# Linear attention and two networks on one core: the attention runs half a batch ahead of the first network

## The chip, the cores and the metric

The kernel runs on one core of a Trainium2 chip. The metric is the device time of one execution in microseconds. TensorE (PE) multiplies matrices, VectorE (DVE) and ScalarE (ACT) work elementwise and can read TensorE's results, GpSimd (POOL) works elementwise on SBUF, and SyncE (SP) issues most of the transfers. Each engine takes its instructions in the order in which they are written; engines wait for each other by semaphores alone.

## What is computed

For 4 batches, 8 heads, 768 steps and a head size of 48, with a decay `alpha` per step:

```python
for t in range(S):
    state = alpha[:, :, t, :, None] * state + np.einsum('bhd,bhe->bhde', k[:, :, t], v[:, :, t])
    y[:, :, t] = np.einsum('bhd,bhde->bhe', q[:, :, t], state)
```

The heads side by side are rows `x` of 384 channels. The first network mixes each row with the one before it, in two ways:

```python
xk = mu_k * x + (1.0 - mu_k) * x_prev
xr = mu_r * x + (1.0 - mu_r) * x_prev
k = np.maximum(xk @ w_k, 0.0)                        # 384 to 1,024
x2 = (k * k @ w_v) / (1.0 + np.exp(-(xr @ w_r)))     # 1,024 to 384
```

The second network takes x2 through `w_in` (384 to 1,024), a Relu, a convolution over three steps, a sigmoid gate and `w_out` (1,024 to 384).

## The kernel before

A batch's attention is cut into six chunks of 128 steps. For each chunk, VectorE runs two scans along time and a product (`keys`), GpSimd makes the decayed queries and pads the values (`queries`), TensorE multiplies queries and keys (`scores`, the step called A1), VectorE masks the result (`probs_keep`), and TensorE makes the update of the state and the outputs (`outputs`, the step A2). ScalarE copies the outputs in nine pieces to `xT`, where channels lie on partitions (`xT_copy`), copies the transposed keys (`knat_copy`) and adds up how far the decays lie out of range (`excess`). VectorE carries the state on (`state_step`).

The first network works on halves of a batch, 384 steps each. X m (`part`, `mixed`, `mix_low`) makes a mixed input of 128 channels by half a batch and splits it into a rounded part and a difference, so that three fast products give nearly the precision of a full one (`split_products`). X 0 to 5 belong to the first half, X 6 to 11 to the second; of each six the first three are for R, the others for K. R t, K t and V t are tiles of TensorE (`tile`): 9 products each for R and K, 24 for V; R 0 to 2, K 0 to 7 and V 0 to 2 belong to the first half. ScalarE reads R with a sigmoid and K with a Relu. VectorE squares K's tiles (`squares`), GpSimd makes the differences, and V 0 and V 3 need the squares of their half one by one. VectorE multiplies V with the sigmoids (`gated_values`), and ScalarE's queue stores the result to x2 in HBM.

All engines walk one list of such steps, each doing its own part of a step. The list `FIRST_ORDER` is run first: the attention of batch 0 and its X. Then a loop of three passes runs `ORDER`: the first network of batch b - 1 with the attention and the X of batch b between its tiles. Last comes `LAST`, the first network of batch 3 alone, with the first two steps of the second network (H 0, H 1) in it, and with the splitting of `w_in` (`second`), x2 (`x_high`, `x_low`) and `w_out` between its K tiles (`SECOND_STEPS`). The second network follows.

Inputs of chunks (`raw`, `vraw`) lie in two buffers by turns. All transfers that SP issues stand in one queue in order: chunks 0 and 1, all parts of the weights, chunk 2 and so on. The weights land in buffers that the first network uses later (`LAND`); `w_high` copies them rounded on ScalarE, `w_low` makes the differences on GpSimd, both at the A2 steps of `FIRST_ORDER`. ScalarE waits there for one semaphore that counts all the weights' transfers:

```python
if moe is None and kind == "A2":
    if n == 0:
        act.wait_ge(w_landed, 16 * len(LAND))
    for m in WEIGHT_STEPS[n]:
        w_high(m)
```

Of the kernel before, what the change touches and what calls it, by code (L numbers as in the profile page):

```python
# [22 lines left out]
ORDER = ([("R", t) for t in range(6)]  # L23
# [5 lines left out]
ATTENTION = ("A1", "A2", "X")  # L29
# [5 lines left out]
TILES = [step for step in ORDER if step[0] not in ATTENTION]  # L35
# [19 lines left out]
LAST = [step for step in ORDER if step[0] not in ATTENTION and step not in (("V", 4), ("V", 5))]  # L55
LAST += [("H", 0), ("V", 4), ("H", 1), ("V", 5)]
# [14 lines left out]
def build(nc, qka, v, mu, w_k, w_v, w_r, w_in, w_out, conv, plain, out, x2_dram, x_general):  # L71
# [3 lines left out]
    def hold(eng, sem, b, per, off):  # L75

        if isinstance(b, int):
# [22 lines left out]
    def network(tag, attends, in_range, x_attended=None):  # L100
# [5 lines left out]
        with every:  # L106
# [82 lines left out]

            used[0] = 0  # L190
# [25 lines left out]
            def tile_bank(kind, n):  # L216
# [3 lines left out]
            flat = [t[:, :] for t in (*mix[2:NMIX - 1], relu[3], *sq)]  # L220
            LAND = ([(wk, 2, 0, TW, mix[0][:, :]), (wk, 2, TW, TW, mix[1][:, :])]
                    + [(wv, g, 0, DM, flat[g]) for g in range(NMIX - 3)]
                    + [(wr, g, 0, DM, relu[g][:, :]) for g in range(GD)]
                    + [(wk, 0, 0, FF, rs[:, 0:FF]), (wk, 1, 0, FF, rs[:, FF:2 * FF]),
                       (wk, 2, S, FF - S, rs[:, 2 * FF:2 * FF + FF - S])]
                    + [(wv, g, 0, DM, flat[g]) for g in range(NMIX - 3, GF)])
            IN_MIX = NMIX - 1
            SRC = {id(wr): w_r, id(wk): w_k, id(wv): w_v}

            consts = sem("consts")  # L230
            raw_in = [attention(f"raw_in{i}") for i in range(2)]
            v_in = [attention(f"v_in{i}") for i in range(2)]
            w_landed = sem("w_landed")
# [78 lines left out]
            def _(sp):  # L312
                def load(b, c):

                    i = c % 2
# [9 lines left out]
                def weights():  # L325
                    sp.dma_start(mus[:, :, :], mu).then_inc(mu_in, 16)
                    for parts, g, at, width, dst in LAND:
                        sp.dma_start(dst, SRC[id(parts)][g, :, at:at + width]).then_inc(w_landed, 16)

# [6 lines left out]
                if attends:  # L336
                    for c in range(NC):
                        if c < 2:
# [7 lines left out]
                else:  # L346
                    weights()
# [20 lines left out]
                sp.wait_ge(tile_done, NT * B + 6)  # L368
# [18 lines left out]
            def _(pool):  # L387
# [19 lines left out]
                def w_low(n):  # L407
                    parts, g, at, width, src = LAND[n]
                    pool.wait_ge(w_hi_done, n + 1)
                    nc.gpsimd.tensor_tensor(parts[1][:, g, at:at + width], src,  # L410
                                            parts[0][:, g, at:at + width].bitcast(f32),
                                            ALU.subtract).then_inc(w_lo_done, 1)

                def queries(b, c):
                    i = c % 2
                    hold(pool, decay_done, b, NC, c + 1)
                    hold(pool, v_in[i], b, 48, 16 * (c // 2 + 1))
                    hold(pool, y_done, b, NC, c - 1)
                    nc.gpsimd.tensor_tensor(qd[i][:, :, 1:GAP], raw[i][:, 0, :, 0:CH], qd[i][:, :, 1:GAP],  # L419
# [3 lines left out]
                    nc.gpsimd.tensor_tensor(vpad[i][:, :, 0, 0:D], vraw[i][:, :, 0:D], wide_ones, ALU.mult)  # L423
                    hold(pool, excess_done, b, 2 * NC, 2 * c + 2)
                    nc.gpsimd.tensor_tensor(vpad[i][:, :, 1, D:PE2], vraw[i][:, :, D:PE2], wide_ones,
# [10 lines left out]
                def run(b, moe):  # L436
# [676 lines left out]
```

## Time and profile before

| what | us |
|---|---|
| median of 3 runs | 660.78 (659.35 to 661.62) |
| the profiled execution | 660.29 |
| its span, first to last instruction | 658.7 |
| busy in the span: TensorE, VectorE, ScalarE, GpSimd | 582.7, 491.8, 313.7, 192.7 |

A span of 658.7 us with TensorE busy for 582.7 leaves 76 us in which it stands still. Where they lie is seen by stage, not from the sums.

### The profile page before, as it was taken

To read this page: it belongs to the slowest core of one execution; us is meant where nothing else is said; L and a number is where in the kernel's file an instruction comes from. 1 tells how busy PE (TensorE), PEld (TensorE's weight loads), DVE (VectorE), ACT (ScalarE), POOL (GpSimd) and SP (SyncE) were. 2 spreads that over 40 slices of the span, in tenths; PEclk is the share of its full clock that TensorE was granted. 3 is DMA by queue.
4 is the path that set the end of the run, shared out by engine and by line. 5 is a ranking of instruction groups with operands and counts; after the bars stand their busy time and mean duration, and the time that the engine had idled before them with its cause. 6 is when DMAs were issued, how large, how long until landed. Compare 5 with 4: busy or idle time off the path is not lost.

```text
span 658.7 us, 10955 instructions
## 1 busy us (share of the span) xinstructions
PE 582.7 (88%) x3690; PEld 565.6 (86%) x3690; DVE 491.8 (75%) x676; ACT 313.7 (48%) x680; POOL 192.7 (29%) x203
## 2 busy tenths in 40 slices
PE   1576689897999898999998998989999999999994
PEld 1466589797998897998898997979999999999993
DVE  6589989989669889669889545675767766767662
ACT  1556736442356342356342330334656656656551
POOL 3376535345235345234355222330000000000000
PEclk9888989999999899999899998989999999999997
DMA  7934323532124422124300140320101101002002
GB/s 133 273 70 77 60 37 67 91 61 49 54 45 82 71 60 48 60 48 79 65 24 0 49 168 13 108 97 25 54 20 72 38 37 73 0 1 73 1 0 76
DMA packets 44729, 40.43 MB, mean 61 GB/s; under 512 B 2833, under 2 KB 42513, under 8 KB 44689
## 3 DMA queue, kind: packets, MB, share of 16 engines
q1 hardware_dynamic: 41232, 35.22, 23.6%
q10 hardware_dynamic: 3456, 4.72, 1.9%
q8 instruction: 20, 0.33, 0.2%
q14 instruction: 21, 0.16, 0.1%
HBM read 30.49 MB, written 9.44 MB: 61 GB/s over the span
## 4 chain that ended last, share of the span: by engine, by line
PE 31%; DVE 29%; issue 16%; ACT 11%; POOL 2%; DVEq 1%; DMA 0%; POOLq 0%; ACTq 0%
PE ps_mm L90 7%; PE ps_mm L91 7%; PE ps_mm L92 7%; DVE cv L773 5%; DVE gate L781 5%; DVE cv L776 4%; ACT cv L544 4%; DVE sq L738 4%; ACT gate L550 4%; PE ps_y L903 2%; ACT h L536 2%; DVE after L680 2%; POOL sqs L452 2%; PE ps_y L905 2%; PE ps_y L904 2%
## 5 line engine op out<-in xcount | busy, mean ns | idle before, releaser
L485 ACT ACTIVATE xT<-ps_y 32x128 f32<-32x128 f32 (+2 forms) x216 | 58.1, 269 | 95.5 <-PE ps_y L905 93.3
L452 POOL TENSOR_TENSOR sqs<-sq,sqs 128x384 fp32r<-128x384 f32 x64 | 74.5, 1165 | 70.3 <-DVE sqs L742 46.5
L90 PE MATMUL ps_mm<-sqs,wv 128*128 128x384 f32 x192 | 67.5, 352 | 6.2 <-POOL sqs L452 6.2
L90 PE MATMUL ps_mm<-xm_k,wk 128*128 128x384 f32 x192 | 66.6, 347 | 0.0
L91 PE MATMUL ps_mm<-sqs,wv 128*128 128x384 f32 x192 | 65.6, 342 | 0.0
L92 PE MATMUL ps_mm<-sqs,wv 128*128 128x384 f32 x192 | 65.5, 341 | 0.0
L92 PE MATMUL ps_mm<-xm_k,wk 128*128 128x384 f32 x192 | 64.5, 336 | 0.0
L91 PE MATMUL ps_mm<-xm_k,wk 128*128 128x384 f32 x192 | 64.5, 336 | 0.0
L738 DVE TENSOR_TENSOR sq<-relu 128x384 f32<-128x384 f32 x64 | 49.4, 772 | 14.5 <-ACT relu L603 14.2
L903 PE MATMUL ps_y<-qd,state 112*96 112x128 f32 x160 | 37.3, 320 | 25.9 <-DVE probs L696 18.4
L603 ACT ACTIVATE relu<-ps_mm 128x384 f32<-128x384 f32 x64 | 31.2, 490 | 58.6 <-PE ps_mm L92 54.4
L550 ACT ACTIVATE gate<-cv 128x768 f32<-128x768 f32 x32 | 27.1, 847 | 61.6 <-DVE cv L776 56.3
L419 POOL TENSOR_TENSOR qd<-raw,qd 112x512 f32<-112x512 f32 x24 | 28.6, 1194 | 92.4 <-DVE qd L689 89.2
L786 DVE TENSOR_TENSOR gs<-gate,gs 128x768 fp32r<-128x768 f32 x32 | 30.7, 959 | 29.8 <-ACT gs L555 29.8
L903 PEld LDWEIGHTS ps_y<-qd,state 112*96 112x96 f32 x160 | 25.9, 194 | 28.7 <-DVE probs L696 17.4
L742 DVE CAST sqs<-sq 128x384 fp32r<-128x384 f32 x64 | 48.4, 756 | 2.5
L725 DVE SCALAR_TENSOR_TENSOR mix<-xT,mus,mix 128x384 f32<-128x384 f32 x48 | 36.5, 761 | 16.8 <-ACT mix L494 16.7
L781 DVE TENSOR_TENSOR gate<-gate,h 128x768 f32<-128x768 f32 x32 | 30.6, 957 | 19.8 <-ACT gate L550 19.4
L90 PEld LDWEIGHTS ps_mm<-sqs,wv 128*128 128x128 f32 x192 | 37.1, 193 | 8.5 <-POOL sqs L452 8.4
L876 PE MATMUL ps_scores<-qd,kd 48*128 48x128 f32 x384 | 28.8, 290 | 17.0 <-POOL qd L419 14.6
L876 PEld LDWEIGHTS ps_scores<-qd,kd 48*128 48x128 f32 x384 | 24.3, 193 | 22.4 <-issue 21.6
L773 DVE SCALAR_TENSOR_TENSOR cv<-h,cw,cv 128x768 f32<-128x768 f32 x32 | 32.6, 1019 | 14.3 <-ACT cv L544 14.3
(141 smaller groups left out, 1706.5 us busy)
## 6 DMA issues: line engine op xcount, KB each, us to landing
raw<-in_qka SPq DMA_DIRECT2D x48, 288.0 KB, 5.4
vraw<-in_v SPq DMA_DIRECT2D x24, 192.0 KB, 2.4
x_scratch<-rs ACTq DMA_DIRECT2D x24, 192.0 KB, 1.8
x<-x_scratch SPq DMA_DIRECT2D x12, 384.0 KB, 4.1
out_y<-ys SPq DMA_DIRECT2D x24, 192.0 KB, 2.0
stage<-in_w_in SPq DMA_DIRECT2D x3, 512.0 KB, 4.2
stage<-in_w_out SPq DMA_DIRECT2D x8, 192.0 KB, 3.3
rs<-in_w_k SPq DMA_DIRECT2D x2, 512.0 KB, 8.9
```

Of the source, the lines that this page charges most:

```text
L90: nc.tensor.matmul(out_ap, w_hi, x_hi, start=first, stop=False)
L91: nc.tensor.matmul(out_ap, w_hi, x_lo, start=False, stop=False)
L92: return nc.tensor.matmul(out_ap, w_lo, x_hi, start=False, stop=last)
L452: nc.gpsimd.tensor_tensor(sqs[1][:, n % GF, :], sq[n % 2][:, :], sqs[0][:, n % GF, :].bitcast(f32), ALU.subtract).then_inc(sq_lo, 1)
L485: last = nc.scalar.activation(xT[q0:q0 + rows, g, 1 + c * CH:1 + (c + 1) * CH], ps_y[r0:r0 + rows, p * CH:(p + 1) * CH], ACT.Copy)
L550: nc.scalar.activation(gate[i % 2][:, :], cv[i % 2][:, :], ACT.Sigmoid).then_inc(gate_done, 1)
L738: nc.vector.tensor_tensor(sq[n % 2][:, :], relu[n % 4][:, :], relu[n % 4][:, :], ALU.mult).then_inc(sq_done, 1)
L742: nc.vector.tensor_copy(sqs[0][:, n % GF, :], sq[n % 2][:, :]).then_inc(sq_hi, 1)
L773: nc.vector.scalar_tensor_tensor(c[:, :], hf[:, 1:1 + S], cw[:, 1, f:f + 1], c[:, :], ALU.mult, ALU.add).then_inc(conv1, 1)
L781: nc.vector.tensor_tensor(gate[i % 2][:, :], gate[i % 2][:, :], h[i % 3][:, 1:1 + S], ALU.mult).then_inc(prod_done, 1)
L876: last = nc.tensor.matmul(ps_scores[:, a * NP + p, :], kd[i][rows, p, :], qd[i][rows, p, 1:GAP], start=True, stop=True)
L903: nc.tensor.matmul(y, state[i][:, p, :], qd[i][:, p, 1:GAP], start=True, stop=False)
```

## The change

The lists are cut in two. `FRONT` is the first half of the network of a batch with the attention chunks 3 to 5 of the same batch and X 6 to 11; `BACK` is the second half of that network with chunks 0 to 2 of the next batch and its X 0 to 5. The kernel runs `START` (chunks 0 to 2 and X 0 to 5 of batch 0) and `FRONT`, then three passes of `BACK` and `FRONT`, then `LAST`, which is now the second half of batch 3 alone. `batch` and `later` tell which batch's network a step belongs to, for the counts of the semaphores. A step S stores the last tile of a half.

Inputs of chunks have three buffers, and a load waits for the chunk two before it rather than one. SP queues chunks 0 and 1, `w_r`, chunk 2, `w_k`, `w_v`, then chunk 3. Each of the three weight matrices has a semaphore. `w_r` is split at A2 0, `w_k` at A2 1, `w_v` at R 0, R 1, R 2 and K 0 of the first `FRONT`; there TensorE waits at R 0, K 0 and V 0 for the differences. The second network's weights are split at K 9, 10, 12 and 13 of `LAST` instead of K 4, 7, 9 and 12, and SP loads them without waiting for the R tiles.

```diff
-ORDER = ([("R", t) for t in range(6)]
-         + [("A1", 0), ("K", 0), ("K", 1), ("A2", 0), ("K", 2), ("K", 3), ("A1", 1), ("K", 4), ("K", 5),
-            ("A2", 1), ("K", 6), ("A1", 2), ("K", 7), ("A2", 2), ("V", 0), ("X", 0), ("X", 1), ("A1", 3),
...
-FIRST_ORDER = ([(kind, c) for c in range(NC - 2) for kind in ("A1", "A2")]
-               + [("A1", 4), ("X", 0), ("X", 1), ("X", 2), ("A2", 4), ("A1", 5), ("X", 3), ("X", 4), ("X", 5), ("A2", 5)]
-               + [("X", m) for m in range(6, 12)])
...
+FRONT = [("R", 0), ("A1", 3), ("R", 1), ("R", 2), ("A2", 3), ("K", 0), ("K", 1), ("A1", 4),
+         ("K", 2), ("K", 3), ("A2", 4), ("K", 4), ("K", 5), ("A1", 5), ("K", 6), ("K", 7), ("A2", 5), ("V", 0),
+         ("X", 6), ("X", 7), ("V", 1), ("X", 8), ("X", 9), ("V", 2), ("X", 10), ("X", 11), ("S", 2)]
+BACK = [("R", 3), ("R", 4), ("R", 5), ("K", 8), ("A1", 0), ("K", 9), ("K", 10), ("A2", 0), ("K", 11), ("A1", 1),
+        ("K", 12), ("K", 13), ("A2", 1), ("K", 14), ("A1", 2), ("K", 15), ("V", 3), ("A2", 2), ("X", 0), ("V", 4),
+        ("X", 1), ("X", 2), ("X", 3), ("V", 5), ("X", 4), ("X", 5), ("S", 5)]
+ORDER = FRONT + BACK
+
+START = [(kind, c) for c in range(NC // 2) for kind in ("A1", "A2")] + [("X", m) for m in range(6)]
...
-WEIGHT_STEPS = [(0, 1, 2, 3), (4, 5, 6), (7, 8, 9), (10, 11), (12, 13, 14, 15), ()]
...
-SECOND_STEPS = {4: 0, 7: 1, 9: 2, 12: 3}
...
+WEIGHT_STEPS = {("A2", 0): (0, 1, 2), ("A2", 1): (3, 4, 5), ("R", 0): (6, 7), ("R", 1): (8, 9), ("R", 2): (10, 11),
+                ("K", 0): (12, 13)}
+WEIGHTS_FOR = {("R", 0): GD, ("K", 0): 2 * GD, ("V", 0): 2 * GD + GF, ("X", 6): 2 * GD + GF}
+
+SECOND_STEPS = {9: 0, 10: 1, 12: 2, 13: 3}
...
+LAST = [step for step in BACK if step[0] in "RKVS" and step not in (("V", 4), ("V", 5), ("S", 5))]
+LAST += [("H", 0), ("V", 4), ("H", 1), ("V", 5), ("S", 5)]
...
+    def later(b):
+
+        return b + 1 if isinstance(b, int) else (b, 1)
+
+    def batch(b, kind, n):
+
+        half = n // GF if kind == "K" else n // GD
+        return B if b is None else b if half else later(b)
...
-                raw = [sb(f"raw{i}", [ROWS, 3, NP, GAP]) for i in range(2)]
-                vraw = [sb(f"vraw{i}", [P, NP, PE2]) for i in range(2)]
+                raw = [sb(f"raw{i}", [ROWS, 3, NP, GAP]) for i in range(3)]
+                vraw = [sb(f"vraw{i}", [P, NP, PE2]) for i in range(3)]
...
-                    hold(sp, kd_done, b, NC, c - 1)
-                    hold(sp, vpad_done, b, NC, c - 1)
+                    i = c % 3
+
+                    hold(sp, kd_done, b, NC, c - 2)
+                    hold(sp, vpad_done, b, NC, c - 2)
...
-                    hold(sp, y_done, b, NC, c - 1)
+                    hold(sp, y_done, b, NC, c - 2)
...
                         if c == 1:
-                            weights()
+                            sp.dma_start(mus[:, :, :], mu).then_inc(mu_in, 16)
+                            weights(wr)
+                        if c == 2:
+                            weights(wk)
+                            weights(wv)
...
-                sp.wait_ge(tile_done, NT * B + 6)
...
+                    if n in (0, GD, 2 * GD):
+                        act.wait_ge(w_landed[GROUP[id(parts)]], 16 * (GF if parts is wv else GD))
...
+                        if first:
+                            for m in WEIGHT_STEPS.get((kind, n), ()):
+                                w_high(m)
...
+                    if isinstance(b, int) and m == 6:
+                        dve.wait_ge(w_lo_done, WEIGHTS_FOR["X", m])
...
+                    if isinstance(moe, int) and n == 0:
+                        dve.wait_ge(w_lo_done, 2 * GD + 2)
...
+                    dve.wait_ge(tile_done, NT * B + PLACE["R", 5] + 1)
...
+                        if first and kind in "RKV" and (kind, n) in WEIGHTS_FOR:
+                            pe.wait_ge(w_lo_done, WEIGHTS_FOR[kind, n])
...
-                run(0, None)
-                pe.wait_ge(w_lo_done, len(LAND))
+                run(0, START + FRONT)
                 with pe.Fori(1, B) as b:
-                    run(b, b)
-                run(None, B)
+                    run(b, BACK + FRONT)
+                run(None, LAST)
```

At the head of each pass, before the first step of its list, VectorE runs `keys(b, 0)` and GpSimd `queries(b, 0)`, in both kernels; further chunks' keys come at the A1 step before theirs.

## Rows read from the trace of the kernel before

**Rows 1.** Busy time by stage: start, first pass, third, last network's parts, second network.
```profile
core 0: us, PE busy (x) PEld busy (x) DVE busy (x) ACT busy (x) POOL busy (x), PEclk, DMA share, GB/s
0.00:73.70 73.70, 39.29 (x292) 36.11 (x293) 57.24 (x83) 36.47 (x97) 40.59 (x50) 0.88 0.66 134
73.70:179.20 105.50, 92.41 (x638) 88.56 (x637) 91.41 (x139) 50.53 (x133) 47.08 (x47) 0.97 0.28 57
...
277.30:375.50 98.20, 92.16 (x637) 88.85 (x635) 81.72 (x123) 44.96 (x118) 41.94 (x42) 0.97 0.21 44
375.50:435.80 60.30, 54.46 (x296) 52.48 (x296) 34.28 (x47) 16.31 (x33) 21.14 (x23) 0.97 0.31 105
435.80:451.60 15.80, 15.80 (x86) 15.80 (x85) 10.76 (x16) 5.43 (x8) 0.00 (x0) 0.91 0.08 26
451.60:658.70 207.10, 196.47 (x1119) 195.08 (x1118) 134.74 (x146) 114.99 (x173) 0.00 (x0) 0.98 0.10 36
```

**Rows 2.** Timeline of TensorE, third pass: start, length, operation, idle time before it.
```profile
286.86 1.16 PE L876 MATMUL ps_scores<-qd,kd 48*128 48x128 f32 x16
...
314.15 0.46 PE L903 MATMUL ps_y<-qd,state 112*96 112x128 f32 x2 [2.29 <-DVE probs L696]
...
322.75 1.16 PE L876 MATMUL ps_scores<-qd,kd 48*128 48x128 f32 x16
...
336.03 0.34 PE L90 MATMUL ps_mm<-xm_k,wk 128*128 128x384 f32 x1
```

**Rows 3.** Timeline of VectorE, third pass.
```profile
288.08 1.37 DVE L696 COPY_PREDICATED probs<-causal,ps_scores 128x1024 f32<-128x1024 int32 x1 [4.90 <-issue]
...
305.74 0.54 DVE L738 TENSOR_TENSOR sq<-relu 128x384 f32<-128x384 f32 x1
...
310.00 0.71 DVE L709 TENSOR_TENSOR grown<-ps_update,state 48x192 f32<-48x192 f32 x2
```

**Rows 4.** Timeline of GpSimd, third pass.
```profile
283.43 1.10 POOL L419 TENSOR_TENSOR qd<-raw,qd 112x512 f32<-112x512 f32 x1 [3.31 <-DVE qd L689]
...
319.77 1.19 POOL L452 TENSOR_TENSOR sqs<-sq,sqs 128x384 fp32r<-128x384 f32 x1
```

**Rows 5.** Timeline of ScalarE, start.
```profile
25.63 0.94 ACT L517 ACTIVATE wk<-mix 128x384 fp32r<-128x384 f32 x2 [5.80 <-DMA sq<-in_w_v]
...
51.18 2.00 ACT L517 ACTIVATE wk<-rs 128x1024 fp32r<-128x1024 f32 x2
...
73.99 2.52 ACT L485 ACTIVATE xT<-ps_y 96x128 f32<-96x128 f32 x9 [2.30 <-PE ps_y L905]
76.54 3.15 ACT L494 ACTIVATE mix<-xT,omm 128x384 f32<-128x384 f32 x6
```

**Rows 6.** Timeline of TensorE, start and first pass.
```profile
30.46 1.78 PE L893 MATMUL ps_update<-vraw,knat 128*112 128x96 f32 x8 [5.88 <-issue]
...
82.83 0.44 PE L90 MATMUL ps_mm<-xm_r,wr 128*128 128x384 f32 x1 [4.16 <-POOL xm_r L433]
```

**Rows 7.** Timeline of VectorE, start.
```profile
29.53 1.65 DVE L680 TENSOR_TENSOR_SCAN after<-raw,starts 112x516 f32<-112x516 f32 x1 [7.24 <-DMA raw<-in_qka]
...
52.72 5.54 DVE L715 TENSOR_TENSOR state<-grown,after 48x192 f32<-48x192 f32 x2
```

**Rows 8.** Transfer rate, first 60 us in 40 slices of 1.5 us.
```profile
GB/s 0 0 0 172 161 146 191 127 145 148 380 398 401 424 406 390 250 151 146 185 131 106 3 0 11 0 5 179 198 141 13 67 164 205 88 1 0 11 117 156
```

**Rows 9.** Timeline of GpSimd, start.
```profile
52.95 4.73 POOL L410 TENSOR_TENSOR wk<-rs,wk 128x1024 fp32r<-128x1024 f32 x2
```

**Rows 10.** Groups of instructions: busy in all, mean ns of one, idle before.
```profile
L738 DVE TENSOR_TENSOR sq<-relu 128x384 f32<-128x384 f32 x64 | 49.4, 772 | 14.5 <-ACT relu L603 14.2
...
L725 DVE SCALAR_TENSOR_TENSOR mix<-xT,mus,mix 128x384 f32<-128x384 f32 x48 | 36.5, 761 | 16.8 <-ACT mix L494 16.7
```

**Rows 11.** Timeline of VectorE, second half of the last first network.
```profile
418.14 0.69 DVE L759 CAST wi<-stage 128x1024 fp32r<-128x1024 f32 x1
...
420.71 0.55 DVE L738 TENSOR_TENSOR sq<-relu 128x384 f32<-128x384 f32 x1
...
432.66 1.03 DVE L742 CAST sqs<-sq 128x384 fp32r<-128x384 f32 x1
```

More of the change, by code:

```diff
@@ L75, in hold @@
     def hold(eng, sem, b, per, off):
+        if isinstance(b, tuple):
+            b, off = b[0], off + per * b[1]
         if isinstance(b, int):
@@ L188, in network @@
             first.close()
+            landing = ExitStack()
+            sb = opener(landing)
+            sb("under_landing", [P, at_sqs], mybir.dt.uint8)
+            sq_landing = sb("sq_landing", [P, 2 * GF * TW])
+            sb("rs_landing", [P, 6 * TW])
+            k_landing = [sb(f"k_landing{i}", [P, GD, S]) for i in range(2)]
+            landing.close()
             used[0] = 0
@@ L346, in _ @@
                 else:
-                    weights()
+                    sp.dma_start(mus[:, :, :], mu).then_inc(mu_in, 16)
+                    for parts in (wr, wk, wv):
+                        weights(parts)
                     attended(0)
@@ L434, in mix_low, with run @@
                                             xm[r][0][:, g, cols].bitcast(f32), ALU.subtract).then_inc(mix_lo, 1)
-                def run(b, moe):
+                def run(b, steps):
+                    first = isinstance(b, int)
                     att = b is not None and attends
@@ L603, in run @@
                             nc.scalar.activation(dst, tile_bank(kind, n), fn).then_inc(tile_read, 1)
-                        if moe is not None and kind == "V" and n:
+                        if first:
+                            for m in WEIGHT_STEPS.get((kind, n), ()):
+                                w_high(m)
+                        if kind == "V" and n % GD:
                             store(moe, n - 1)
-                        if att and moe is not None and (kind, n) == ("R", 5):
+                        if kind == "S":
+                            store(moe, n)
+                        if att and (kind, n) == ("R", 5):
                             excess(b, 0)
@@ L619, in _ @@
                     act.wait_ge(bounds_done, 1)
-                run(0, None)
+                run(0, START + FRONT)
                 with act.Fori(1, B) as b:
-                    run(b, b)
-                run(None, B)
+                    run(b, BACK + FRONT)
+                run(None, LAST)
                 for s in stored:
@@ L798, in out_copy, with run @@
                     nc.vector.tensor_copy(ys[n][:, :], ps_o[n]).then_inc(outs_dve, 1)
-                def run(b, moe):
+                def run(b, steps):
+                    first = isinstance(b, int)
                     att = b is not None and attends
@@ L803, in run @@
                         keys(b, 0)
-                    for kind, n in FIRST_ORDER if moe is None else LAST if b is None else ORDER:
+                    for kind, n in steps:
+                        moe = batch(b, kind, n)
                         if kind == "H":
                             step(n)
-                        if moe is None and (kind, n) == ("A2", 0):
+                        if first and (kind, n) == ("A2", 0):
                             dve.wait_ge(mu_in, 16)
@@ L824, in run @@
                                     keys(b, n + 1)
-                                if moe is None:
+                                if first and n < NC // 2:
                                     probs_keep(b, n)
@@ L837, in run @@
                                 wo_low(g)
-                run(0, None)
+                run(0, START + FRONT)
                 with dve.Fori(1, B) as b:
-                    run(b, b)
-                run(None, B)
+                    run(b, BACK + FRONT)
+                run(None, LAST)
                 for i in range(HEAD, NH):
@@ L969, in add_to_outs, with run @@
                         last.then_inc(o_step, 1)
-                def run(b, moe):
-                    for kind, n in FIRST_ORDER if moe is None else LAST if b is None else ORDER:
-                        if b is not None and attends and kind == "A1":
+                def run(b, steps):
+                    first = isinstance(b, int)
+                    for kind, n in steps:
+                        moe = batch(b, kind, n)
+                        if attends and kind == "A1":
                             scores(b, n)
-                        if b is not None and attends and kind == "A2":
+                        if attends and kind == "A2":
                             outputs(b, n)
-                        if moe is not None and kind in "RKV":
+                        if first and kind in "RKV" and (kind, n) in WEIGHTS_FOR:
+                            pe.wait_ge(w_lo_done, WEIGHTS_FOR[kind, n])
+                        if kind in "RKV":
                             tile(moe, kind, n)
@@ L980, in run @@
                             hidden(n)
-                run(0, None)
-                pe.wait_ge(w_lo_done, len(LAND))
+                run(0, START + FRONT)
                 with pe.Fori(1, B) as b:
-                    run(b, b)
-                run(None, B)
+                    run(b, BACK + FRONT)
+                run(None, LAST)
                 for i in range(HEAD, NH - 1):
```

113 lines of the change are left out of this document (50 added, 63 removed), and 3 rows, old and new, of the table ORDER.

## The prediction

> **What bounds the kernel.** I read the busy time by stage first [rows 1]. The first 73.7 us hold the attention of batch 0 alone: TensorE is busy for 39.3 of them. Then come three passes of the loop (105.5, 98.1 and 98.2 us), in which TensorE is busy 92 us and VectorE 82; the first network of batch 3 without attention (375.5 to 451.6, 76.1); and the second network (207.1), in which TensorE hardly pauses. Nothing in the change touches that last stage, so four stages decide.
>
> The reader should next look at what TensorE waits for inside a pass. In the third pass A2 2 waits 2.29 us for a VectorE mask [rows 2]; in all TensorE is idle for 6 us of the pass (98.2 less 92.2 busy). The granted clock is 0.97 on average [rows 1]: 6% of the pass at the half level, 2.9 us lost, 1.5 for each of the two waits over 2 us. Work at full clock is then 98.2 - 6 - 2.9 = 89.3 us, or 44.7 per half batch. VectorE has 16 us of slack per pass, but not where it is wanted: from the first mask of the pass (288.08) [rows 3] to the last difference of squares that V0 needs, which GpSimd ends at 320.96 [rows 4], VectorE runs without pause. That chain of 32.9 us sets the pass from A1 0 to V0.
>
> **The change part by part.** The whole sum is: start + first FRONT + three passes (BACK, FRONT) + last BACK + second network.
>
> *Start.* Three chunks and X 0 to 5 instead of six and X 0 to 11. Today ScalarE waits 5.80 us at A2 0 for the last weight to land [rows 5], so the copy of knat behind it is late and TensorE waits 5.88 us at 30.46 [rows 6]; VectorE waits 7.24 us for chunk 2, which is queued behind all weights [rows 7]. With a semaphore per group only w_r must be there, and chunk 2 stands in the queue ahead of w_k and w_v. The transfers run at about 150 GB/s for chunks and 400 for weights [rows 8]: chunk 1 is in at about 15, w_r (0.58 MB) at 17, chunk 2 (0.77 MB) at 22, w_k and w_v (3.1 MB) at 30, chunk 3 at 35. Now the walk along ScalarE: A2 0's products end at about 23; nine copies of xT take 2.5, three of w_r 1.5, knat 0.5, so A2 1 starts at 27.5 and not 30.46. It ends at about 33, by the clock between 31 and 34.3. Then xT 2.5, three copies of w_k at 1.0, knat 0.5: 39.5. A2 2 takes 3.4 at full clock and 6.8 at half (54 products of the R tiles in 9.5 us are 0.175 each, a V tile of 24 is 4.2, and of the 11.8 us found below for an A2 and two V tiles 3.4 are left); I take 5, as TensorE has stood still before it. xT again 2.5: X 0 starts at 47. (Copies: 0.94 for two of 384 columns, 2.00 for two of 1,024, 2.52 for nine of xT [rows 5].) Today it is 6.3 us from the first part of X 6 (76.54) [rows 5] to R3 (82.83) [rows 6]. R0 starts at 53, bounds 51 and 57. Start: 73.7 - 53 = 20.7 less.
>
> *First FRONT.* This is half a batch that used to be in the first pass. 44.7 of work, 0.5 for A2 5's mask, and 1.8 for half clock after TensorE has stood still during X 0 to 2 (R3 at 82.83 comes after such a standstill of 4.16 us [rows 6], one of the losses that make the first pass 105.5 and not 98.2). 47. The eight copies and eight subtractions of w_v also move here, beside the R tiles, where ScalarE and GpSimd have room: cost 0, bound below. The new waits are covered: w_r's differences are done at about 30, w_k's at 47 (three at 2.4, behind the copies that end at 39), ahead of R0 at 53; w_v's, about 0.9 each by width, some 16 us after R0, while V0, for which TensorE waits, is due 36 after it. VectorE's wait before the first square and before X 6 asks for no more than these.
>
> There is a row that warns of GpSimd's part: two state products of VectorE, 1.0 to 1.7 us elsewhere, took 5.54 us [rows 7] while GpSimd subtracted w_k for 4.73 us [rows 9]. The Trainium skill ("SBUF — State Buffer", Who interferes with whom) says that a VectorE instruction with two SBUF inputs and a GpSimd instruction that reads SBUF use one shared port, and that the later one blocks until the first ends. The row agrees. By the row, the eight w_v subtractions could hold VectorE for as long as they last; that is rival 3.
>
> *The pass.* Its steps are the same, in another order. Old: R0 to R5 (9.5 us of TensorE) come together and hide the keys of chunk 0, so A1 0 follows R5 at once (286.86) [rows 2]. New: BACK starts with R3 to R5 and K8, 6.3 us. On VectorE the keys of chunk 0 stand behind the gating of V2, X 10, X 11. Today qd is done at 284.53 [rows 4], 7.2 after the end of V5 (277.3), with X 11 alone between; X 10 adds 1.9 (0.76 for its first instruction [rows 10], 1.1 taken for cast and subtraction). So A1 0 starts at 9.1, 2.8 after TensorE is free.
>
> Then the chain: masks begin 1.2 after A1 0, at 10.3. It holds the same steps as today's 32.9 us, less one square (K8 is squared before): 31.4. V3's last products can start at 41.7, V3 ends at 42.4. TensorE alone would be through V3 at 35: a wait of about 7 in V3, where today there are 2.29 in A2 2. And today A2 2 is inside the chain's time; in BACK it stands behind V3. After it come A2 2, V4, V5: today A1 3, V1, A2 3, V2 take 13.3 (322.75 to 336.03), and A1 is about 1.5 of it (1.16 for its scores, then four transposes) [rows 2]; so 11.8, and 1.5 for the clock. BACK ends at 55.7. FRONT starts well: keys of chunk 3 are made in BACK, and X 3 to 5 have the R tiles as cover; 44.7 of work, 0.1 to 0.5 of waits. A pass is 100.5 instead of 98.2, and bounds are 98.2 (the waits of BACK fall into VectorE's slack as today) and 104 (rival 2).
>
> *Last BACK.* R3 to K8 take 6.3, the Relu 0.6: the first square starts at 6.9. Then VectorE has eight squares, three splits of w_in, three differences of x2. Today's second half, with one split, takes 0.9 and then 418.14 to 433.69; a split is 2.57 (418.14 to 420.71) [rows 11]. With two more: 0.9 + 15.55 + 5.1 = 21.6, to 28.5. V3 ends 2.1 after the last cast (433.69; the stage up to V3's end is the one to 435.8 [rows 1]), 30.6; from there to the end of V5 it is 15.8 as today [rows 1]. 46.5, and 0.5 for w_in's landing, as its loads are issued only when the last mixing is done: 47. TensorE's own work would be 37; this end gets no cheaper by half, since work for the second network that was spread over 16 K tiles is pressed into 8.
>
> *No cost on the path:* the third ring buffer (one more set of memsets, 1.5 us, in front of keys that wait for their first transfer anyway; without that cover 1.5), the removed wait of SP, the stores moved to S.
>
> **The sum.** 53 + 47 + 3 x 100.5 + 47 + 207.1 = 655.6 against 658.7. Around the span lie 1.6 us (660.29 - 658.7): 657.2. The median of the runs is 0.5 above the profiled one: 657.7. Put as differences: start -20.7, first FRONT +47, three passes 301.5 against 301.8 (the first loses 7 less, each of the three costs 2.3 more), end -29.1.
>
> **Rivals.** *1. The passes don't get longer.* VectorE's slack of 16 us speaks for it, V3's place right behind K15 against it. 98.2 a pass: 657.7 - 6.9 = 650.8.
>
> *2. The passes get much longer, and the kernel slower.* Place: VectorE's chain in BACK. A pair of squares behind keys, while GpSimd works on the same chunk, takes 4.26 us (305.74 to 310.00) [rows 3], and not the 3.1 of the means (0.77 for a square [rows 10], its cast taken alike). If the seven squares of the chain all run at that price, it is 3 us longer in each pass, V3 waits for all of it, and the pass is 103.5: 666.7. It decides from 1.7 us per pass on (662.8).
>
> *3. The weights' subtractions hold VectorE in the first FRONT.* Eight at 0.9 us, 7.1, against 1 us of slack ahead of chunk 5's mask: +6, 663.7. Against it speaks that VectorE's work in that stretch is thin beside the R tiles. (It is the rule of the Trainium skill, named above.)
>
> *4. The start isn't shortened so far.* Chunk 3 comes after all weights, and its keys stand ahead of the mask of chunk 2; if it lands at 41 and not 35, R0 is at 59: 663.7.
>
> *5. Gains and losses cancel* at today's time.
>
> **Chances.** The forecast 0.45 (own range 653 to 663, from a pass of 99.5 to 101.5 and a start of 51 to 55: 0.29 faster, 0.12 same, 0.04 slower); rival 1 0.20 (faster); rival 2 0.18 (slower); rival 3 0.07 (0.02 same, 0.05 slower); rival 4 0.06 (0.02 same, 0.04 slower); rival 5 0.04 (same). A measurement here tells 0.3%, 2 us, from no change: faster 0.49, same 0.20, slower 0.31. From 648 to 667 about 0.2 is left out, half on either side, by a start at 51 with short passes, and by long passes with rivals 3 or 4.
>
> **What would show it.** R0 at 53; ScalarE no longer waiting for a weight; in each BACK a wait of TensorE before A1 0 of 2 to 3 us and one inside V3, released by GpSimd's difference of squares, of 6 to 7; a granted clock below 0.97 in the passes; V2 to V2 in 100.5; last BACK 47 with several waits in V3. Wrong would be: V3 that runs through, a pass of 98 or less, R0 later than 57, or a second network that no longer takes 207.

## The result, and the profile after

The changed kernel takes 676.97 us (median of 4 runs, 676.17 to 677.70) against 661.04 for the kernel before on the same chip: a ratio of 1.0245, 95% interval 1.0223 to 1.0267. It is slower; the forecast was 657.7, faster by 0.3 to 0.5%, with a range up to 667. The profiled execution took 676.87 with a span of 675.2, and the sum in the prediction was 655.6 of span. 19.6 us have to be found. (Here and below medians are over all runs of a kernel; ratios leave disturbed runs out.)

The busy times by the stages of the new order (start, first FRONT, three passes, last BACK up to V3's last products and from there to V5, second network), the answer to [rows 1]:

```profile
core 0: us, PE busy (x) PEld busy (x) DVE busy (x) ACT busy (x) POOL busy (x), PEclk, DMA share, GB/s
0.00:53.40 53.40, 21.30 (x148) 19.68 (x149) 37.55 (x63) 25.10 (x60) 25.94 (x33) 0.90 0.87 170
53.40:106.10 52.70, 50.18 (x315) 48.37 (x316) 36.93 (x55) 23.38 (x62) 27.93 (x27) 0.88 0.20 42
106.10:208.10 102.00, 91.12 (x636) 87.61 (x635) 79.51 (x123) 43.97 (x117) 42.17 (x43) 0.97 0.30 59
208.10:316.60 108.50, 94.08 (x636) 90.77 (x636) 78.63 (x123) 43.98 (x117) 42.05 (x43) 0.92 0.27 55
316.60:423.90 107.30, 93.05 (x635) 89.75 (x635) 78.76 (x123) 43.97 (x117) 41.58 (x43) 0.92 0.16 33
423.90:454.60 30.70, 24.28 (x124) 22.32 (x124) 22.02 (x31) 10.80 (x22) 11.76 (x16) 0.90 0.53 187
454.60:469.60 15.00, 15.00 (x85) 15.00 (x85) 10.75 (x16) 5.54 (x9) 0.00 (x0) 0.97 0.08 28
469.60:675.20 205.60, 195.53 (x1120) 194.19 (x1118) 134.73 (x146) 114.96 (x173) 0.00 (x0) 0.99 0.10 36
```

The start is 53.4 (forecast 53), the first FRONT 52.7 (47), the passes 102.0, 108.5 and 107.3 (100.5 each), the last BACK 45.7 (47), the second network 205.6 (207.1). The miss lies in the first FRONT, 5.7 us, and in the passes, 16.3, of which 14.8 are in the second and third. TensorE's busy time in those two is 2 to 3 us longer than in the first, at a granted clock of 0.92: it waits longer and then works at the half level.

What TensorE waits for, the rows that answer to [rows 2]: R0 at 53.43, then A1 0 and V3 of each pass. The number in brackets is the idle time ahead.

```profile
53.43 0.66 PE L89 MATMUL ps_mm<-xm_r,wr 128*128 128x384 f32 x1 [9.11 <-POOL xm_r L450]
114.92 1.16 PE L904 MATMUL ps_scores<-qd,kd 48*128 48x128 f32 x16 [2.33 <-issue]
146.87 0.69 PE L89 MATMUL ps_mm<-sqs,wv 128*128 128x384 f32 x1 [6.15 <-POOL sqs L471]
221.20 2.08 PE L904 MATMUL ps_scores<-qd,kd 48*128 48x128 f32 x16 [6.63 <-issue]
254.71 0.69 PE L89 MATMUL ps_mm<-sqs,wv 128*128 128x384 f32 x1 [5.46 <-POOL sqs L471]
...
329.48 2.08 PE L904 MATMUL ps_scores<-qd,kd 48*128 48x128 f32 x16 [6.42 <-issue]
...
363.40 0.69 PE L89 MATMUL ps_mm<-sqs,wv 128*128 128x384 f32 x1 [5.45 <-POOL sqs L471]
```

The first pass is as it was forecast: 2.33 at A1 0 (2.8), 6.15 in V3 (7). In the second and third A1 0 waits for 6.63 and 6.42, and its scores run at half clock, 2.08 instead of 1.16. What A1 0 waits for are the keys of chunk 0, the first work of VectorE in a pass. VectorE's rows there (the first, at 109.82, is the pass that is entered without a jump back):

```profile
109.82 1.68 DVE L701 TENSOR_TENSOR_SCAN after<-raw,starts 112x516 f32<-112x516 f32 x1 [0.51 <-issue]
...
210.94 0.36 DVE L752 CAST xm_k<-mix 128x384 fp32r<-128x384 f32 x1
216.51 1.23 DVE L701 TENSOR_TENSOR_SCAN after<-raw,starts 112x516 f32<-112x516 f32 x1 [5.21 <-issue]
...
324.78 1.23 DVE L701 TENSOR_TENSOR_SCAN after<-raw,starts 112x516 f32<-112x516 f32 x1 [5.00 <-issue]
```

VectorE stands still for 5 us at each jump back to the head of its loop, and waits for nothing that the profile shows. Beside it the queue that carries instructions moves three packets at 212 to 220 and four at 318 to 330; in the kernel before it moves one between 170 and 200, around the first jump, and none from 200 to 330, and VectorE's keys of chunk 0 follow 0.41 us after the jump (279.43). The page's rows of that queue, of the kernel after and then of the kernel before:

```profile
q14 instruction: 30, 0.25, 0.1%
```

```profile
q14 instruction: 21, 0.16, 0.1%
```

So the main theory was: at each jump back VectorE's own code is fetched again, and whether it must be goes by where the loop lies in the program. In the built programs VectorE's loop has 264 instructions (265 before) and begins 38 instructions later than before, since more of the work now stands ahead of it. The Trainium skill ("Runtime: NRT & Kernel Launch", Instruction fetch mechanics) states a rule for it: most engines hold two blocks of 256 instructions, fetch only ahead, and a taken branch to a block that is no longer held waits for a transfer. By that rule a loop just longer than one block lies in two or in three, by where it begins. The page names no duration for such a wait; the rows give 5.0 and 5.2 us.

### The profile page after: what moved, and what is told of

Its sections match the earlier page's. It is cut to its first block, busy times and chain, and to the rows that moved or that the text cites. A ratio compares the mean times of both kernels' runs of the same rounds, so it can differ in the third digit from the quotient of the medians.

```text
span 675.2 us, 10965 instructions
## 1 busy us (share of the span) xinstructions
PE 584.5 (87%) x3690; PEld 567.7 (84%) x3690; DVE 478.9 (71%) x679; ACT 311.7 (46%) x676; POOL 191.4 (28%) x201
## 4 chain that ended last, share of the span: by engine, by line
PE 41%; DVE 24%; issue 16%; ACT 13%; POOL 4%; DVEq 0%; DMA 0%; POOLq 0%; ACTq 0%
PE ps_mm L89 9%; PE ps_mm L90 8%; PE ps_mm L91 8%; DVE cv L799 5%; DVE gate L807 4%; DVE cv L802 4%; ACT cv L566 4%; ACT gate L572 4%; PE ps_scores L904 3%; PE ps_y L932 3%; PE ps_y L933 3%; PE ps_y L931 3%; PE ps_update L921 2%; ACT h L558 2%; ACT xT L504 2%
## 5 line engine op out<-in xcount | busy, mean ns | idle before, releaser
L471 POOL TENSOR_TENSOR sqs<-sq,sqs 128x384 fp32r<-128x384 f32 x64 | 72.9, 1139 | 55.9 <-DVE sqs L767 52.1
L89 PE MATMUL ps_mm<-xm_k,wk 128*128 128x384 f32 x192 | 68.6, 358 | 0.0
L90 PE MATMUL ps_mm<-xm_k,wk 128*128 128x384 f32 x192 | 65.8, 342 | 0.0
L91 PE MATMUL ps_mm<-xm_k,wk 128*128 128x384 f32 x192 | 65.6, 342 | 0.0
L904 PE MATMUL ps_scores<-qd,kd 48*128 48x128 f32 x384 | 31.6, 309 | 30.0 <-issue 15.4
L904 PEld LDWEIGHTS ps_scores<-qd,kd 48*128 48x128 f32 x384 | 26.7, 210 | 35.8 <-issue 35.5
L767 DVE CAST sqs<-sq 128x384 fp32r<-128x384 f32 x64 | 52.0, 812 | 2.5
L812 DVE TENSOR_TENSOR gs<-gate,gs 128x768 fp32r<-128x768 f32 x32 | 30.7, 959 | 29.7 <-ACT gs L577 29.7
L746 DVE SCALAR_TENSOR_TENSOR mix<-xT,mus,mix 128x384 f32<-128x384 f32 x48 | 32.5, 678 | 19.3 <-ACT mix L513 19.3
L450 POOL TENSOR_TENSOR xm_r<-mix,xm_r 128x384 fp32r<-128x384 f32 x16 | 19.9, 1246 | 79.5 <-DVE xm_r L752 79.5
L773 DVE TENSOR_TENSOR rs<-ps_mm,rs 128x384 f32<-128x384 f32 x24 | 13.3, 556 | 40.1 <-PE ps_mm L91 40.0
```

Of the source, the lines that this page charges most:

```text
L471: nc.gpsimd.tensor_tensor(sqs[1][:, n % GF, :], sq[n % 2][:, :], sqs[0][:, n % GF, :].bitcast(f32), ALU.subtract).then_inc(sq_lo, 1)
L746: nc.vector.scalar_tensor_tensor(mixing, xT[:, g, 1 + half * TW:1 + (half + 1) * TW], mus[:, r, g:g + 1], mixing, ALU.mult, ALU.add).then_ ...
L767: nc.vector.tensor_copy(sqs[0][:, n % GF, :], sq[n % 2][:, :]).then_inc(sq_hi, 1)
L904: last = nc.tensor.matmul(ps_scores[:, a * NP + p, :], kd[i][rows, p, :], qd[i][rows, p, 1:GAP], start=True, stop=True)
```

## Experiments

Ratios are to the kernel before on the chip of that run. Spans are of profiled executions.

**1 and 2. VectorE's loop is moved, nothing else.** One-element memsets into a spare tile, in a stretch in which VectorE is idle ahead of its loop; 12 in the first kernel, 72 in the second.

```diff
                             if kind == "A2" and n < NC - 1:
                                 state_step(b, n)
+                                if first and n == 2:
+                                    for i in range(12):
+                                        nc.vector.memset(spare[0:1, i:i + 1], 0.0)
```

> Kernel after with 12 one-element memsets ahead of VectorE's loop, in a stretch (45.0 to 47.7 us) in which VectorE stands idle: no dependence changes, only where VectorE's loop of 264 instructions lies. Theory (VectorE's own code is fetched again at each jump back, because the loop lies over one border too many): the 5.2 and 5.0 us of standing still ahead of keys 0 in passes 2 and 3 go, with the half clock after them; passes 2 and 3 fall from 108.5 and 107.3 to about 102.5, the whole to 664 to 666. If the border lies elsewhere than I think, a shift of 12 may not be enough and the next run (72) decides. Rival (the new order itself makes keys 0 late: the chunk's input, or the squares of the batch before): nothing moves, 677.

> The same with 72 memsets (some 0.7 us more on VectorE in its idle stretch). Theory: as with 12, 664 to 666, by a wider margin from the border; should 12 have done nothing and this do it, the border is one that only the loop's end crosses. Rival (new order): 677 to 678.

Measured: 669.19, ratio 1.0173 (1.0114 to 1.0233), and 667.70, 1.0161 (1.0106 to 1.0217); spans 668.1 and 666.2. VectorE's standstill is gone, and the instruction queue is back at 20 and 22 packets. The row at the second jump of the first of these kernels:

```profile
317.20 1.74 DVE L702 TENSOR_TENSOR_SCAN after<-raw,starts 112x516 f32<-112x516 f32 x1 [0.45 <-issue]
```

From R0 to R0 the second and third passes took 108.52 and 107.30 in the kernel after (162.85 to 271.37 to 378.67). With 72 memsets:

```profile
162.75:264.86 102.11, 91.25 (x635) 87.74 (x635) 79.48 (x124) 43.93 (x117) 42.18 (x42) 0.97 0.30 59
264.86:368.15 103.29, 93.19 (x635) 89.88 (x635) 79.45 (x124) 43.91 (x117) 41.97 (x42) 0.93 0.26 51
```

10.4 us in two passes. A shift of 12 is enough, and 72 is no worse, so it isn't how much code stands ahead of the loop but where the loop lies. The whole is 2 to 5 us more than expected, and still slower than before: the standstill is half of the miss, not all.

**3. The old order, with its loop at the place of the new one's.** 38 such memsets in the kernel before, at the state step of A2 0.

> Kernel before with 38 memsets ahead of VectorE's loop, which puts its loop of 265 instructions at the place where that of after lies. Theory: the old order now shows the stall too, about 5 us ahead of keys 0 at each of the jumps back (passes 2 and 3), and more instruction transfers there; 661 becomes 668 to 673. Rival (the stall belongs to the new order): 661, no stall.

Measured: 664.23, ratio 1.0094 (1.0055 to 1.0133), and 30 instruction packets instead of 21. The standstill is there at both jumps; TensorE's first scores after the first of them stand last:

```profile
187.61 1.23 DVE L681 TENSOR_TENSOR_SCAN after<-raw,starts 112x516 f32<-112x516 f32 x1 [4.99 <-issue]
...
288.67 1.23 DVE L681 TENSOR_TENSOR_SCAN after<-raw,starts 112x516 f32<-112x516 f32 x1 [4.95 <-issue]
```

```profile
192.25 1.16 PE L880 MATMUL ps_scores<-qd,kd 48*128 48x128 f32 x16 [1.72 <-issue]
```

So the standstill doesn't need the new order. What it costs goes by the order: the 9.5 us of R0 to R5 at the head of the old pass hide all but 1.72 and 1.68 of it, where the new pass has 6.3 us of R3 to K8 and already waits 2.3 without it. The two passes took 101.10 and 100.18, the kernel before's 98.22 and 98.16: 4.9 us together, and by the ratio the whole is 6 us longer. I had expected 7 to 12.

**4. TensorE is kept at work ahead of R0.**

```diff
+                        if first and attends and (kind, n) == ("R", 0):
+                            for i in range(40):
+                                last = nc.tensor.matmul(ps_mm[NBANK - 1][:, 0:P], ident[:, :], ident[:, :],
+                                                        start=(i == 0), stop=(i == 39))
+                            last.then_inc(warmed, 1)
+                            pe.wait_ge(warmed, 1)
```

> The kernel with 12 memsets and, in TensorE's 9.1 us of waiting ahead of R0 (44.3 to 53.4), 40 matmuls of the unit matrix into an unused bank, which nothing reads. Theory (the first FRONT lost 4 to 5 us to TensorE's clock, half at 53.4 to 62.9 after the idle stretch): R0 starts at 53.4 or up to 0.5 later at full clock, R0 to R2 and scores 3 take about 4.5 us less, the first FRONT about 48.5 instead of 52.7, the whole 3 to 5 us below the run with 12 memsets alone. Rival (in that stretch VectorE or GpSimd set the end, TensorE's speed is hidden): A2 3 to V0 start where they did, difference under 1 us.

Measured: 663.84, ratio 1.0104 (1.0047 to 1.0161), 5.4 below the first experiment and 3.9 below the second; its longest run, 665.07, is shorter than the shortest of those two, 666.83. In the kernel after, two stretches behind R0:

```profile
53.40:58.00 4.60, 4.57 (x21) 4.16 (x23) 3.01 (x5) 1.31 (x3) 2.65 (x3) 0.50 0.00 0
58.00:62.00 4.00, 4.00 (x21) 3.78 (x18) 3.23 (x6) 2.06 (x5) 1.63 (x2) 0.50 0.01 2
```

The granted clock there is 0.50, the level of 1.2 GHz, after 9.11 us without work. With the filling it is 1.00 from R0 on, and R0 to A1 0 takes 58.17 (53.16 to 111.33) instead of 61.34 in the kernel with 72 memsets. Not all comes back, because another engine then is late. TensorE's, VectorE's and GpSimd's rows of that stretch:

```profile
74.46 0.46 PE L936 MATMUL ps_y<-qd,state 112*96 112x128 f32 x2 [2.60 <-DVE probs L719]
```

```profile
62.59 7.95 DVE L738 TENSOR_TENSOR state<-grown,after 48x192 f32<-48x192 f32 x2
```

```profile
64.41 5.91 POOL L430 TENSOR_TENSOR wv<-k_landing,wv 128x384 fp32r<-128x384 f32 x6
```

Two products of VectorE that take 0.7 to 1.5 in the passes take 7.95, and end when GpSimd's six subtractions of w_v end. It is rival 3 of the prediction: VectorE is held for as long as the subtractions last. TensorE's wait for it is 2.60, where the rival had put 6; run 10 takes it up.

**5. The kernel after, again.**

> Kernel after unchanged, as a measure for the other runs on this chip: ratio to the kernel before 1.0245 as before, R0 to R0 of the passes 108 (162.85 to 271.37, and 107.3 for the next).

Measured: 677.49, ratio 1.0325 (1.0251 to 1.0398; the kernel before ran from 652.1 to 661.5 here); R0 to R0 108.41 and 107.43. The standstills are there again, 5.00 and 5.32.

One thing is not the same. Behind the same wait of 9.11 ahead of R0 the half clock ends at about 56.6 here, and in the first execution at 62.9. The first FRONT takes 49.5 us instead of 52.7, without any filling. TensorE then waits 1.44 for VectorE at A2 4, as GpSimd's subtractions hold VectorE's products for 4.98:

```profile
53.73:103.23 49.50, 45.55 (x315) 43.93 (x316) 41.41 (x55) 23.24 (x62) 27.79 (x27) 0.97 0.23 45
```

```profile
63.54 4.98 DVE L736 TENSOR_TENSOR state<-grown,after 48x192 f32<-48x192 f32 x2
```

```profile
75.14 0.46 PE L931 MATMUL ps_y<-qd,state 112*96 112x128 f32 x2 [1.44 <-DVE probs L717]
```

The first FRONT of run 4, with the filling, takes 49.4. So what the filling gains has to be read from the times of the runs: a profile of each kernel doesn't show it, as the length of the half clock differs from execution to execution.

**6. VectorE's queue in BACK.** V3's wait was forecast, at 7 us, as the price of the order. But the trace shows what VectorE does after it (kernel with 72 memsets, second pass):

```profile
244.99 0.53 DVE L762 TENSOR_TENSOR sq<-relu 128x384 f32<-128x384 f32 x1
245.55 1.16 DVE L768 CAST sqs<-sq 128x384 fp32r<-128x384 f32 x1
250.08 0.56 DVE L774 TENSOR_TENSOR rs<-ps_mm,rs 128x384 f32<-128x384 f32 x1 [3.37 <-PE ps_mm L91]
...
258.74 0.62 DVE L747 SCALAR_TENSOR_TENSOR mix<-xT,mus,mix 128x384 f32<-128x384 f32 x1 [5.71 <-ACT mix L514]
```

From the keys of chunk 0 (211.67) to the square of K15, VectorE has no pause longer than half a us; right behind it has 3.37 and 5.71. In front of that square stand the mask of chunk 2 and the keys of chunk 3, 4.3 us (240.67 to 244.99), which are needed only behind V3.

```diff
-        ("K", 12), ("K", 13), ("A2", 1), ("K", 14), ("A1", 2), ("K", 15), ("V", 3), ("A2", 2), ("X", 0), ("V", 4),
+        ("K", 12), ("K", 13), ("A2", 1), ("K", 14), ("K", 15), ("A1", 2), ("V", 3), ("A2", 2), ("X", 0), ("V", 4),
```

> With 12 memsets as in the first experiment, and in BACK A1 2 behind K15 instead of ahead of it: the squares of K15 then stand ahead of probs 2 and keys 3 (1.37 and 3.3 us) in VectorE's queue. Theory (VectorE, without a pause from keys 0 at 211.7 to the squares of K15 at 246.7, is the bound of BACK, and V3 waits 5.4 to 6.2 for its work, while VectorE stands idle for 3.4 and 5.7 us right behind): V3's wait falls to under 2 us, the pass from 102 to 103 to 97 to 99, the whole 10 to 16 below the kernel with 12 memsets alone (666.2 to 668.1 span): 651 to 657. Rival (the wait is only moved to A2 2, R0 or A2 5, since VectorE's work per pass is the same): under 4 us gained.

Measured: 646.63, ratio 0.9830 (0.9756 to 0.9904), span 646.0, more gained than expected; one step moved by one place, with the 12 memsets. V3's waits in the second pass are 0.25 and 0.51 instead of 6.14. The passes R0 to R0:

```profile
157.88:252.17 94.29, 88.85 (x635) 85.34 (x635) 79.64 (x124) 43.91 (x117) 42.57 (x42) 1.00 0.31 63
252.17:347.25 95.08, 90.13 (x634) 86.84 (x635) 79.66 (x124) 43.91 (x117) 42.53 (x42) 0.98 0.27 56
```

VectorE's work is the same to 0.2 us; the pass is 8 us shorter than in the kernel with 72 memsets, more than the wait. 5.2 to 5.4 of it are time in which TensorE stood still, and 2.4 and 3.1 are shorter busy time: TensorE hardly falls to the half clock any more (1.00 and 0.98 granted, instead of 0.97 and 0.93).

**7. All of BACK's attention one K later.**

```diff
-BACK = [("R", 3), ("R", 4), ("R", 5), ("K", 8), ("A1", 0), ("K", 9), ("K", 10), ("A2", 0), ("K", 11), ("A1", 1),
-        ("K", 12), ("K", 13), ("A2", 1), ("K", 14), ("A1", 2), ("K", 15), ("V", 3), ("A2", 2), ("X", 0), ("V", 4),
+BACK = [("R", 3), ("R", 4), ("R", 5), ("K", 8), ("K", 9), ("A1", 0), ("K", 10), ("K", 11), ("A2", 0), ("K", 12),
+        ("A1", 1), ("K", 13), ("K", 14), ("A2", 1), ("K", 15), ("A1", 2), ("V", 3), ("A2", 2), ("X", 0), ("V", 4),
```

> As the last, and all of BACK's attention one K later: K8, K9, A1 0, K10, K11, A2 0, K12, A1 1, K13, K14, A2 1, K15, A1 2, V3, A2 2. Theory: besides V3's wait, A1 0's wait for keys 0 (2.3 us in every pass) is covered by K9 (1.7 us), 1.7 to 2.3 more per pass, the whole 5 to 7 below the last: 645 to 651. Rival (VectorE sets BACK's length, so that filling TensorE earlier only lengthens V3's wait): the same as the last within 2.

Measured: 645.00, ratio 0.9813 (0.9746 to 0.9880): 1.6 below the last, where I expected 5 to 7. The rival was right. A1 0's wait falls from 2.3 to 0.76, but others take its place:

```profile
211.57 1.16 PE L908 MATMUL ps_scores<-qd,kd 48*128 48x128 f32 x16 [0.76 <-issue]
227.34 0.46 PE L935 MATMUL ps_y<-qd,state 112*96 112x128 f32 x2 [1.23 <-DVE probs L718]
238.37 0.44 PE L89 MATMUL ps_mm<-sqs,wv 128*128 128x384 f32 x1 [1.19 <-POOL sqs L472]
```

VectorE's chain sets BACK's length; what TensorE does ahead of time it waits for later.

**8. Both, with the filled start.** The seventh kernel with the edit of the fourth.

> As the last, with the 40 matmuls of the unit matrix in TensorE's idle stretch ahead of R0. Theory: the first FRONT gains the same 3 to 4 us as it did without the new order of BACK (668.1 and 666.2 to 661.6 of span): 641 to 647. Rival (the gain was of that run's start alone): under 1.

Measured: 641.76, ratio 0.9777 (0.9708 to 0.9847), span 638.5. R0 to A1 0 is 58.20 (53.63 to 111.83) against 61.50 in run 7 (55.34 to 116.84). The effect holds beside the other order: none of these four runs (640.10 to 643.76) is as long as the shortest of run 7 (644.23).

**9. The other part alone.** The ring of three, the queue and the semaphores of the weights, in the old order and lists.

> One part of the change alone: the ring of three chunk inputs and the weights queued by use with a semaphore per group, in the old order (a whole batch of attention ahead of the first network; loop, last pass and second network as before). VectorE's loop begins 3 instructions later than in the kernel before. Theory (what the new order brings is the hidden half batch, what this part brings is the 5.9 us that TensorE and ActE waited for the weights at 25.6 to 30.5 and part of VectorE's 7.2 for the second chunk): loop entered at 66 to 69 instead of 73.7, the whole 4 to 7 us below the kernel before. Rival (the start is bound by the chunks' landing, as the weights only take the bandwidth at another time): within 2 us of the kernel before.

Measured: 654.79, 665.81, 665.81 and 667.84 against 657.89 (655.25 to 660.84); the spread doesn't allow a ratio, and what this part is worth by itself stays open. The profiled execution is the one of 667.84, and in it the start is no shorter: A2 5 of batch 0 begins its outputs at 74.73, in the kernel before at 71.11, and not 5 to 8 us earlier. VectorE's first scans of chunks 2, 3 and 4:

```profile
22.24 1.23 DVE L702 TENSOR_TENSOR_SCAN after<-raw,starts 112x516 f32<-112x516 f32 x1 [0.16 <-DMA raw<-in_qka]
...
35.08 1.23 DVE L702 TENSOR_TENSOR_SCAN after<-raw,starts 112x516 f32<-112x516 f32 x1 [2.45 <-DMA raw<-in_qka]
...
48.98 1.23 DVE L702 TENSOR_TENSOR_SCAN after<-raw,starts 112x516 f32<-112x516 f32 x1
```

Chunk 2 is 7.3 us earlier than in [rows 7], as the queue lets it be; but chunk 3 now stands behind all weights and is 1.7 earlier (36.78 before), and chunk 4 is 2.4 later (46.57 before). It waits for no transfer: ahead of it VectorE waits 3.77 for TensorE's A2 2 (43.40), and its two state products take 4.74 (44.15). In this execution what the queue gives is gone after two chunks. In the changed kernel, whose start ends after A2 2, a part of it is left: its products start at 39.05, before at 42.85.

**10. The low parts of w_v on VectorE.** GpSimd's `w_low` skips the last six, VectorE makes them behind R2 and behind the square of K1, with a semaphore of their own.

```diff
+                        if first and (kind, n) in (("R", 2), ("K", 1)):
+                            for m in (8, 9, 10, 11) if kind == "R" else (12, 13):
+                                w_low(m)
```

> As the eighth run, and the last six low parts of w_v made by VectorE (0.56 each, in its gaps of the first FRONT) instead of GpSimd (1.0 to 1.16 each, back to back). In the run with the warm clock VectorE's two multiplications of state 4 took 7.95 us (1.0 to 1.5 in the passes), just as long as GpSimd's six subtractions took beside it, and A2 3 then waited 2.6 for probs 4. Theory (GpSimd's subtractions hold VectorE; in the kernel after it is hidden by TensorE's half clock, with TensorE at full clock it shows): the multiplications fall to 1 to 2 us, that wait goes, 2 to 3 us less in all: 638 to 640. Rival (VectorE's queue is too long there in any case, and takes 3.4 us more of work): 0 to 1 us.

Measured: 642.78, ratio 0.9769 (0.9713 to 0.9825): no gain that can be told from run 8's 0.9777. The mechanism shows:

```profile
67.41 1.22 DVE L740 TENSOR_TENSOR state<-grown,after 48x192 f32<-48x192 f32 x2
```

1.22 instead of 7.93 in run 8, and A2 4, the step that waits for it, waits 0.49 instead of 2.63. But R0 to A1 0 is 57.71, only 0.5 less: here TensorE fell to half clock after a 2.50 us wait at A2 5 (88.26), in run 8 after the same wait it did not. In run 11, with the same first FRONT at a clock of 1.00, it is 56.37 (60.22 to 116.59), 1.8 less.

**11. The low parts of x2 behind the squares, in the last BACK.**

```diff
-                            else:
-                                for g in range(GD):
-                                    x_low(0, g)
+                        if b is None and (kind, n) == ("V", 3):
+                            for g in range(GD):
+                                x_low(0, g)
```

> As the last, and in the last BACK the three low parts of the second network's first input (3.5 us on VectorE) behind the squares of K15 instead of ahead of those of K13: the first product that needs them, H0, comes behind V3. Theory (VectorE's queue is what V3 waits 2.5 and 3.06 for in the last BACK): those waits fall by 2.5 to 3.5 us, 635.5 to 637.5. Rival (H0 then waits as long for the low parts): same as the last.

Measured: 640.69, ratio 0.9730 (0.9690 to 0.9771), the lowest of all, though the intervals of runs 8, 10 and 11 overlap. V3's waits in the last BACK are 2.27, 0.74, 0.76 and 0.61 instead of 2.82 and 2.54: 1.0 to 1.2 us gained, a third of what I expected, as the squares ahead of K15 come one by one. First FRONT with first BACK, two passes and the rest:

```profile
60.22:157.31 97.09, 89.16 (x635) 85.56 (x635) 86.50 (x128) 47.00 (x125) 46.29 (x44) 1.00 0.30 60
157.31:251.86 94.55, 88.93 (x634) 85.49 (x635) 80.03 (x124) 43.92 (x117) 42.34 (x42) 1.00 0.32 63
251.86:346.44 94.58, 88.94 (x635) 85.51 (x635) 80.12 (x124) 43.92 (x117) 42.35 (x42) 1.00 0.27 56
346.44:641.70 295.26, 280.70 (x1640) 276.47 (x1640) 203.23 (x250) 151.44 (x257) 31.49 (x34) 0.98 0.14 48
```

## Why the prediction was wrong

**The pass** is the step that failed. It was put at 100.5, with bounds of 98.2 and 104 that held only known waits of other engines. Two passes took 108.5 and 107.3. Within it, the term that failed is A1 0, "2.8 after TensorE is free": it took the way of VectorE from the end of one pass to the keys of the next from the kernel before, whose jump back cost 0.41, and so put the jump back at nothing.

- 10.4 us of the 16.3 are VectorE's code, fetched again at the two jumps back. Runs 1 to 3 show that it goes by where the loop lies and not by the order, and run 3 that the old order would have hidden most of it. No rival held it. The rule was in the Trainium skill's page on the launch, cited above; an instruction count of the part ahead of the loop would have raised the question, though which place is a bad one no row of the kernel before could tell.
- What is left, 5.9 us or 2 per pass, lies inside the stated bounds. The chain was right: from the first mask to V3's last products 31.4 were forecast and 30.7 measured (217.98 to 248.72, run 2); A1 0's wait 2.33 for 2.8, V3's 6.15 for 7. Not foreseen were 1.2 us ahead of R0, where X 0's difference is late (162.85), and 1.2 at A2 5 (192.94) where 0.1 to 0.5 had been allowed.
- Rival 2 had the right sign for another cause. The pair of squares at 4.26 us is there (K12 and K13, 228.77 to 233.03 in run 6), but not for all seven, and the chain wasn't longer than forecast.

**The first FRONT** was mis-sized: 47 forecast, 52.7 measured. The half clock was in the sum with 1.8 us, taken from R3's standstill of 4.16 [rows 6]. Here it lasts from 53.43 to 62.9, 9.5 us at half the rate, so 4.7, or 2.9 more. The wait at A2 5, 2.49 instead of 0.5, makes 2.0 more, and the clock behind it (0.66 at 90 to 95, an estimated 1.7) more than covers what is left. In run 5's execution the half clock lasts 2.8 us, so 1.4, close to the 1.8 of the sum, and the FRONT takes 49.5; there the wait at A2 5, again 2.50, is the larger part of the miss. That wait could have been read from the kernel before, where A2 5 waits as long in each pass:

```profile
358.69 0.43 PE L903 MATMUL ps_y<-qd,state 112*96 112x128 f32 x2 [2.50 <-issue]
```

**Rival 3** didn't decide the result: in the kernel after, TensorE at half clock was late itself, and the state products took 1.85 (65.90). It is true where the clock comes back sooner, 4.98 (run 5) and 7.95 (run 4), and then worth about 1.8 by run 11 against run 8, not 6.

**The start** was right in this execution, 53.4 for 53. Of the 20.3 us that were taken from it, 3.8 are the queue's (A2 2 at 39.05 for 42.85), the rest the half batch's; in run 9's profiled execution nothing of the queue's part is left at the end of a whole batch. Rival 4 didn't come: the keys of chunk 3 start at 33.37, after a wait of 2.38. But in the executions of runs 6 and 11, with the same steps up to A2 2, its place shows. The keys of chunk 3 start at 34.79 and 37.23, run beside GpSimd's subtractions of w_k and take about 7 us instead of 3; the mask of chunk 2 behind them is late, and R0 comes at 57.14 and 60.22. The rows of run 11, VectorE's, GpSimd's and TensorE's:

```profile
41.09 3.44 DVE L714 TENSOR_TENSOR_SCAN qd<-raw,seeds 112x516 f32<-112x516 f32 x1
```

```profile
37.90 8.80 POOL L431 TENSOR_TENSOR wk<-sq_landing,wk 128x1024 fp32r<-128x1024 f32 x3 [5.12 <-ACT wk L543]
```

```profile
45.95 0.74 PE L947 MATMUL ps_y<-qd,state 112*96 112x128 f32 x2 [3.83 <-DVE probs L721]
```

**The last BACK** (45.7 for 47) and the second network (205.6 for 207.1) were right.

**What was right and not used:** the prediction saw V3's wait of 7 us and called it the order's price. Run 6 shows that it was the price of one place in VectorE's queue. Without the wait and without the refetch the same idea is 1.7% faster than the kernel before (1.0 to 2.4%), and 2.7% with the edits of runs 4, 7, 10 and 11. Not tried was any shift between 0 and 12, so where exactly the border lies stays open.

## What to carry to other kernels

When code moves across a loop's head, compare what an engine does at the jump back with its first entry: here a standstill that waited for nothing, with packets on the instruction queue beside it, was the engine's own code, and a dozen instructions more ahead of the loop ended it. When a wait is put down to a busy engine, look at what that engine does right after: if it then stands idle, the order of its queue is the bound and not its work. And a wait can cost TensorE twice, once for the time and once for the clock after it. Before a stage's time in one profile is called an effect, look at the same stage in a second execution of the same kernel: the first FRONT took 52.7 us in one and 49.5 in the other.

## What the hardware did that I had not expected

A jump back cost VectorE 4.95 to 5.32 us in six of six cases with the loop at the bad place (the kernel after twice, run 3), and 0.41 to 0.49 in all other kernels. GpSimd, at work without a gap from 62.01 to 70.32 in run 4, the last 5.91 on six subtractions, held two VectorE products for 7.95 us. The Trainium skill ("SBUF — State Buffer", Who interferes with whom) describes the block, and the row agrees. The clock comes back at different times behind the same wait: 9.11 us ahead of R0 were followed by 9.5 us of half clock in one execution of the kernel after and by 2.8 in another. And the clock after a short wait can't be read from the wait's length: ahead of A1 0 TensorE waited 2.31 us at 216.78 and at 318.89 in run 2, and the scores took 1.16 in the one case and 2.08 in the other.
